# Retention attention with routed experts: where q, k and the weights are scaled and split

### What is the reference?

```python
def _attn_ref(q, k, v):
    scores = scale * np.matmul(q, k.transpose(0, 1, 3, 2))
    gamma = 1.0 - 2.0 ** (-5.0 - np.arange(H))
    rel = pos[:, None] - pos[None, :]
    Dmat = np.where(rel >= 0, gamma[:, None, None] ** rel[None, :, :], 0.0)
    return np.matmul(scores * Dmat[None], v)

# then, per token: e from argmax of x @ w_gate (or the previous token's e, by w_local),
#   out = p[e] * (relu(x @ w1[e]) @ w2[e])
# then: h = relu(x @ w_in); u, v = halves of h; out = (u * (w_spatial @ norm(v) + b)) @ w_out
```

### Which lines change?

q is no longer loaded to a buffer of its own and scaled by GpSimd. Two DMAs write it, unscaled, straight into the zero-padded blocks, of which there are now three; the decay of q is multiplied into the outputs by VectorE as it takes them out of PSUM, which ScalarE did before by a copy. k's decay, now one number a row and head, is multiplied in by ScalarE. All 16 pieces of `w_lo` are made by GpSimd, a whole piece at a time. The state sum has two PSUM banks, the scores two instead of three, and TensorE issues a step's state matmul ahead of the scores of two steps later. A pair's weights are loaded one pair earlier; the filling of `y_slots` comes earlier in the queue; the first four gathers of `x` are issued together. The core of the diff:

```diff
+QB = 3
...
-        score_ps = ps[0:R, 0:3, 0:2 * R]
...
+        score_ps = ps[0:R, 0:2, 0:2 * R]
...
+        state_ps = [ps[:, bank, 0:DH] for bank in (2, 6)]
...
-                sp.dma_start(q_in[:, u, :], q_t[ds(n, 1)].rearrange("a p s -> (a p) s")).then_inc(q_here[u], 16)
...
+                if n >= QB:
+                    sp.wait_ge(out_ready, steps_before(n + 1 - QB) + PRIME_OUT)
+                for h in range(2):
+                    d = slice(h * DH, (h + 1) * DH)
+                    sp.dma_start(q_blocks[d, n % QB, h, :], q_t[ds(n, 1)][:, d, :].rearrange("a p s -> (a p) s")).then_inc(q_here[n % QB], 16)
                 sp.wait_ge(out_ready, steps_before(n + 1))
                 sp.dma_start(k_in[:, hp, :], k_t[ds(n, 1)].rearrange("a p s -> (a p) s")).then_inc(k_here[hp], 16)
...
-                if n:
-                    weights_in(n - 1)
-            weights_in(NPAIRS - 1)
+                weights_in(n)
+            for t in range(SURE, TILES):
+                sp.dma_start(y_slots[t * P:(t + 1) * P, :], no_rows).then_inc(y_filled, 16)
...
+            def whole_lo(n, hi_made):
+                hi, lo = weights_of(n)
+                pool.wait_ge(hi_done, hi_made)
+                nc.gpsimd.tensor_tensor(lo, stage[:, n % HP, :], hi.bitcast(F32), ALU.subtract).then_inc(split_done, 1)
...
+            for n in range(2 * NP_E):
+                whole_lo(n, 2 * n + 2)
...
+            for t in range(4):
+                gather_x(t)
+            for t in range(4):
+                gathered(t)
...
-                pe.wait_ge(state_ready, (RN - 1) * n + c + 2)
+                pe.wait_ge(state_ready, (RN - 1) * n + c + 1)
                 for d in heads:
-                    mm = nc.tensor.matmul(state_ps[d, :], k_dec[:, hp % 2, c, d], v_in[:, hp, c, d])
...
+                    mm = nc.tensor.matmul(state_ps[c % 2][d, :], k_dec[:, hp % 2, c, d], v_in[:, hp, c, d])
...
+                if c < RN - 1:
+                    state_of(i, b2, hp, c)
...
+            def scale_k(n, h):
+                b, hp, u = n // HP, n % HP, n % 2
+                d = slice(h * DH, (h + 1) * DH)
+                act.wait_ge(kn_here[u], 16 * (n // 2 + 1))
+                act.wait_ge(out_ready, steps_before(n - 1) + PRIME_OUT)
+                ins = nc.scalar.mul(k_dec[:, u, :, d], kn_in[:, u, :, d], k_decay_c[:, 2 * hp + h:2 * hp + h + 1])
+                if h:
+                    ins.then_inc(k_scaled, 1)
+            act.sem_inc(k_scaled, 2)
+            act.wait_ge(inside_in, 16)
+            for h in range(2):
+                scale_k(0, h)
+            for n in range(NPAIRS):
+                if n + 1 < NPAIRS:
+                    for h in range(2):
+                        scale_k(n + 1, h)
+                if n:
                     rows_of(n - 1, 0)
                     rows_of(n - 1, 1)
-                if n and c >= 3:
-                    weights_hi(n - 1, c - 3)
+                for part in range(2):
+                    weights_hi(n, part, 2)
...
-                        in1=state_ps, op0=ALU.mult, op1=ALU.add).then_inc(state_ready, 1)
-            def weights_lo(n, part):
-                dve.wait_ge(hi_done, 2 * n + part + 1)
-                first = part * (PIECE // 2)
-                col = (n % NP_E) * PIECE + first
-                hi, lo = (w[:, n // NP_E, col:col + PIECE // 2] for w in (w_hi, w_lo))
-                nc.vector.tensor_tensor(lo, stage[:, n % HP, first:first + PIECE // 2], hi.bitcast(F32),
-                                        ALU.subtract).then_inc(split_done if part else held, 1)
...
+            def decay_out(i, b2, hp, c):
+                n = pair(i, b2, hp)
+                m, t = steps_before(n) + c, width(c)
+                dve.wait_ge(out_ready, m + 1 + PRIME_OUT)
+                if c == 0:
+                    if n >= 2:
+                        dve.wait_ge(turned, 2 * (n - 1))
+                    if n == 0:
+                        dve.wait_ge(q_decay_in, 16)
+                    if n == 1:
+                        dve.wait_ge(decays_rest_in, 16)
+                nc.vector.tensor_tensor(x_turned[:, n % 2, c * R:c * R + t], out_ps[:, m % 2, 0:t], q_decay_c[:, hp, 0:t],
+                                        ALU.mult).then_inc(out_copied, 1)
...
+                if m:
+                    decay_out(*STEPS[m - 1])
...
-                if c == 0 and n > 1:
-                    weights_lo(n - 2, 1)
-                if c == 4 and n:
-                    weights_lo(n - 1, 0)
-            weights_lo(NPAIRS - 2, 1)
```

More of the change, by code:

```diff
@@ L49, in decay_tables @@
     q_decay = (ofrow.T[:, :, None] ** (i + 1)[None, None, :]) * scale
-    k_decay = ofrow[None, :, :] ** (C - 1 - i)[:, None, None]
+    k_decay = gamma[None, :] ** (C - 1 - i)[:, None]
     s_decay = ofrow.T ** C
@@ L110, in build @@
     add_const("k_decay", kd_np)
-    K_END = rows_const.shape[1]
     add_const("s_decay", sd_np)
@@ L174, in build @@
     routing_from = cursor[0]
-    q_in = place("q_in", [P, 2, S], F32)
     k_in = place("k_in", [P, HP, S], F32)
@@ L178, in build @@
     v_in = place("v_in", [R, HP, RN, P], F32)
-    q_blocks = place("q_blocks", [P, 2, 2, S], F32)
+    q_blocks = place("q_blocks", [P, QB, 2, S], F32)
     k_dec = place("k_dec", [R, 2, RN - 1, P], F32)
@@ L288, in build @@
     q_decay_c = cc("q_decay").rearrange("r (a i) -> r a i", a=HP)
-    k_decay_c = cc("k_decay", R).rearrange("j (a r) -> j a r", a=HP)
+    k_decay_c = cc("k_decay", R)
     s_decay_c = cc("s_decay")
@@ L296, in build @@
         ps = ctx.enter_context(nc.psum_tensor("ps", [P, 8, BANK], F32))
-        score_ps = ps[0:R, 0:3, 0:2 * R]
+        score_ps = ps[0:R, 0:2, 0:2 * R]
         out_ps = ps[:, 3:5, 0:R]
         turn_ps = [ps[0:C, bank, 0:(NC // 2) * (P + G)].rearrange("p (c w) -> p c w", c=NC // 2) for bank in (5, 7)]
-        state_ps = ps[:, 6, 0:DH]
+        state_ps = [ps[:, bank, 0:DH] for bank in (2, 6)]
         q_decay_in = sem("q_decay_in")
-        k_decay_in = sem("k_decay_in")
         inside_in = sem("inside_in")
@@ L311, in build @@
         gate_in = sem("gate_in")
-        q_here = [sem(f"q_here{u}") for u in range(2)]
+        q_here = [sem(f"q_here{u}") for u in range(QB)]
         kn_here = [sem(f"kn_here{u}") for u in range(2)]
@@ L316, in build @@
         stage_in = [sem(f"stage_in{u}") for u in range(HP)]
-        first_q = sem("first_q")
-        first_k = sem("first_k")
-        q_scaled = sem("q_scaled")
         k_scaled = sem("k_scaled")
@@ L335, in build @@
         zeroed = sem("zeroed")
+        rest_zeroed = sem("rest_zeroed")
         v_zeroed = sem("v_zeroed")
@@ L414, in width, with hi_count @@
             return R if c < RN - 1 else REM
-        EARLY = 2
+        def hi_count(n):
+            return 2 * 2 * NP_E + n - 2 * NP_E + 1
         STEPS = [(i, b2, hp, c) for i in range(B // 2) for b2 in range(2) for hp in range(HP) for c in range(RN)]
[L419 to L427, removed]
         def hold(eng):
@@ L499, in weights_in @@
                 sp.dma_start(stage[:, hp, :].rearrange("p (k f) -> p k f", k=src.shape[1]), src).then_inc(stage_in[hp], 16)
-            sp.dma_start(consts[:, 0:R], consts_dram[:, P:P + R]).then_inc(q_decay_in, 16)
             PAIRS = [(i, half, hp) for i in range(B // 2) for half in range(2) for hp in range(HP)]
@@ L504, in _ @@
                 u = hp % 2
[L505 to L509, removed]
-                sp.dma_start(q_in[:, u, :], q_t[ds(n, 1)].rearrange("a p s -> (a p) s")).then_inc(q_here[u], 16)
+                if n >= QB:
[3 more added lines that the diff above has]
+                    sp.dma_start(q_blocks[d, n % QB, h, :], q_t[ds(n, 1)][:, d, :].rearrange("a p s -> (a p) s")).then_inc(q_here[n % QB], 16)
                 sp.wait_ge(out_ready, steps_before(n + 1))
                 sp.dma_start(k_in[:, hp, :], k_t[ds(n, 1)].rearrange("a p s -> (a p) s")).then_inc(k_here[hp], 16)
+                if n == 0:
+                    sp.dma_start(consts[:, 0:R], consts_dram[:, P:P + R]).then_inc(q_decay_in, 16)
                 sp.wait_ge(k_scaled, n + 1)
@@ L540, in _ @@
                              lists.rearrange("a (b s) -> b a s", b=B)[b + 1:b + 2, :, FULL:S]).then_inc(lists_in, 16)
-            for t in range(SURE, TILES):
-                sp.dma_start(y_slots[t * P:(t + 1) * P, :], no_rows).then_inc(y_filled, 16)
             with sp.Fori(2, E) as e:
@@ L581, in _, with weights_of @@
             pool.sem_inc(split_done, HP)
-            pool.sem_inc(k_scaled, 3)
+            def weights_of(n):
+                return (w[:, n // NP_E, n % NP_E * PIECE:(n % NP_E + 1) * PIECE] for w in (w_hi, w_lo))
+            def whole_lo(n, hi_made):
+                hi, lo = weights_of(n)
+                pool.wait_ge(hi_done, hi_made)
+                nc.gpsimd.tensor_tensor(lo, stage[:, n % HP, :], hi.bitcast(F32), ALU.subtract).then_inc(split_done, 1)
             nc.gpsimd.memset(lists_tok[:, :, :], 0.0).then_inc(slots_now, 1)
```

(117 more changed lines are left out.)

### What does the profiler show before the change?

One profiled execution on the slowest core, in us unless ns is written; L12 is line 12 of the kernel. 1 busy time (PEld: TensorE's weight loads), 2 busy tenths in 40 slices (PEclk: granted clock), 3 DMA queues, 4 the chain that ended last, 5 costly groups with the idle time before them and its releaser, 6 DMA issues.

```text
span 675.4 us, 13023 instructions
## 1 busy us (share of the span) xinstructions
PE 641.2 (95%) x4265; PEld 551.9 (82%) x4266; DVE 283.6 (42%) x574; ACT 196.7 (29%) x420; POOL 376.6 (56%) x257
## 2 busy tenths in 40 slices
PE   6888788899999999999999999999999999999997
PEld 5777677797888888888888888788998998998996
DVE  4666776682122333223323312345364176056040
ACT  1334433402122122222212222234523435144212
POOL 3776776056469999999999996988030020000000
PEclk9999999979999999999999999999999999999999
DMA  9988886217934444444444443342021011100102
GB/s 300 360 259 271 266 269 196 54 51 217 334 105 138 140 155 123 129 152 140 139 133 133 146 148 95 100 139 55 27 79 48 16 32 64 48 1 14 49 1 79
DMA packets 59829, 87.85 MB, mean 130 GB/s; under 512 B 5568, under 2 KB 33120, under 8 KB 59680
## 3 DMA queue, kind: packets, MB, share of 16 engines
q1 hardware_dynamic: 41504, 63.97, 30.0%
q0 software_dynamic: 3440, 11.27, 5.8%
q10 hardware_dynamic: 14848, 12.08, 5.6%
HBM read 71.30 MB, written 17.84 MB: 132 GB/s over the span
## 4 chain that ended last, share of the span: by engine, by line
PE 88%; DVE 5%; issue 3%; ACT 2%; DMA 1%; POOL 0%; DVEq 0%; ACTq 0%; SPq 0%; POOLq 0%
PE ps L878 33%; PE ps L868 22%; PE ps L748 4%; PE ps L799 4%; PE ps L915 3%; PE ps L875 3%; PE ps L879 3%; PE ps L784 2%; PE ps L866 2%; PE ps L869 2%; PE ps L778 2%; PE ps L723 2%; PE ps L896 1%; PE ps L764 1%; PE ps L1056 1%
## 5 line engine op out<-in xcount | busy, mean ns | idle before, releaser
L648 POOL TENSOR_TENSOR w_lo<-stage,w_hi 128x1024 f32 x48 | 115.3, 2402 | 8.0 <-POOL w_hi L646 8.0
L646 POOL TENSOR_TENSOR w_hi<-stage,zero 128x1024 f32 x48 | 92.4, 1926 | 5.8 <-issue 5.8
L868 PE MATMUL ps<-w_lo,w_hi 128*128 128x288 f32 (+1 forms) x252 | 86.0, 341 | 0.0
L424 POOL TENSOR_TENSOR q_blocks<-q_in,consts_sb 64x512 f32<-64x512 f32 (+2 forms) x61 | 57.4, 941 | 38.7 <-PE ps L784 31.8
L878 PE MATMUL ps<-w_lo,ht_hi 128*128 x184 | 72.8, 395 | 0.0
L878 PE MATMUL ps<-w_lo,xt_hi 128*128 x184 | 72.7, 395 | 0.0
L1472 DVE TENSOR_TENSOR xt_lo<-ps,xt_hi 128x512 fp32r<-128x512 f32 x25 | 17.3, 692 | 119.8 <-ACT xt_hi L1144 119.8
L868 PE MATMUL ps<-w_hi 128*128 128x288 f32 (+1 forms) x189 | 64.6, 342 | 0.0
L868 PE MATMUL ps<-w_hi,w_lo 128*128 128x288 f32 (+1 forms) x189 | 64.6, 342 | 0.0
L878 PE MATMUL ps<-w_hi,ht_hi 128*128 x161 | 63.7, 396 | 0.0
L878 PE MATMUL ps<-w_hi,ht_lo 128*128 x161 | 63.6, 395 | 0.0
(11 more groups left out here) (207 smaller groups left out, 1488.6 us busy)
## 6 DMA issues: line engine op xcount, KB each, us to landing
stage<-in_w SPq DMA_DIRECT2D x64, 512.0 KB, 3.6
y_slots<-y_sb ACTq DMA_DIRECT2D x24, 256.0 KB, 2.3
q_in<-in_q_t SPq DMA_DIRECT2D x16, 288.0 KB, 3.1
k_in<-in_k_t SPq DMA_DIRECT2D x16, 288.0 KB, 3.6
x_rows<-x_sb ACTq DMA_DIRECT2D x16, 288.0 KB, 5.3
kn_in<-in_k_n SPq DMA_DIRECT2D x16, 256.0 KB, 4.5
v_in<-in_v_n SPq DMA_DIRECT2D x16, 256.0 KB, 4.4
out<-out_sb SPq DMA_DIRECT2D x16, 256.0 KB, 2.0
```

The lines of the kernel that those rows point to most:

```text
L424: return eng.tensor_tensor(q_blocks[d, u, h, t].rearrange("p (c t) -> p c t", c=n), q_in[d, u, t].rearrange("p (c t) -> p c t", c=n), q_de ...
L646: nc.gpsimd.tensor_tensor(hi, stage[:, j % HP, :], zero[:, 0:1].broadcast_to([P, PIECE]), ALU.add).then_inc(hi_done, 1)
L648: nc.gpsimd.tensor_tensor(lo, stage[:, j % HP, :], hi.bitcast(F32), ALU.subtract).then_inc(split_done, 1)
L868: nc.tensor.matmul(to, *p, start=False, stop=False)
```

### How fast was the old version?

| | |
|---|---|
| median of 3 runs | 677.56 us (676.93 to 679.76) |
| the profiled execution | 677.39 us, span 675.4 us |
| busy, share of the span | TensorE 95%, its weight loads 82%, VectorE 42%, ScalarE 29%, GpSimd 56% |
| chain that ended last, by engine | PE 88%, DVE 5%, issue 3%, ACT 2%, DMA 1% |
| mean DMA rate | 130 GB/s |

### Faster or slower?

The kernel now needs 2.8% less time.

The changed kernel takes 658.96 us (656.52 to 660.78, 4 runs) against 677.28 us before on the same chip: a ratio of 0.972, 95% interval 0.968 to 0.976. The profiled execution took 658.43 us, span 656.6 us. The time lies in the predicted range and 3 us under the predicted 662.

A forecast was written before the change was run, and what follows sets the result against it. Attention was taken as bound by TensorE plus one wait a pair for VectorE's state copy. At most 17.9 us plus about 1, with 3 kept back, gave 677.5 - 15.5 = 662 us, 654 to 671 in 8 of 10 cases.

The forecast's parts named there:

- What bounds attention: Attention, 7.44 us a pair: TensorE busy about 6.1 us, the rest mostly one wait of state matmul L764, 17.9 us in all.
- Why the copy comes late: VectorE, in fixed order, first makes the lo weights, 1228 ns a half piece; the change takes 2.5 us a pair off it.
- Two banks for the state sum let TensorE run ahead: In attention, two PSUM banks for the state sum were to let TensorE run a step ahead of VectorE; no separate size.
- Output scaling on VectorE: Four 128x128 and one 128x64 product a pair, estimated at about 1.6 us; VectorE falls from some 5.6 to 4.8 us.
- The sum: At most 17.9 us saved, plus about 1 us at the end, 3 kept back: 677.5 - 15.5 = 662.
- TensorE's floor of 6.1 us a pair: TensorE's share of a 7.44 us pair in attention, from its busy 33.37 and 32.03 us of 40.
- The 3 us kept back for new waits: Held back from the saving for new waits in the tight exchange of TensorE and VectorE.
- about 1 us expected at the end of attention: Saving of about 1 us where copies queue behind weights at the end.
- The transfers as the way to slower: Loads start only when the third pair before is finished; waiting 0.5 us longer a pair would give 685; slower 0.05.

### Why was the prediction right, and where its reasons were not?

The main cause of the gain: in the kernel before, each pair of heads went once around a ring of three engines. TensorE turned the outputs; ScalarE copied the rows and an output and then made the hi half (the rounded part) of a weight piece; VectorE stood waiting for that half in its fixed order, made the lo half (the remainder), then the mask and the state copy; TensorE's state matmul waited for the copy. The ring took 7.44 us, and TensorE's own work takes 5.89. The change cuts the ring in two ways: GpSimd makes the lo weights, and the hi weights of a piece are made one pair earlier. Attention then runs at TensorE's pace.

That the wait in the ring was the cause is shown by the old kernel with nothing but the lo weights made one pair later: its time went to 0.9718 of the old kernel's, where the whole change gives 0.972, and its spacing to 6.08 us. The amount of work on VectorE is not it. With the lo weights a pair later, the two lo halves of a pair took 0.68 and 1.30 us; in the old kernel with GpSimd's scaling cut to a few columns they took only 0.69 us each, but still waited for the hi weights, and the spacing was 6.79 us.

Point by point:

- **What bounds attention: right.** The prediction took TensorE as the bound and the one wait a pair for VectorE's state copy as the loss, and added up 17.9 us of it. The gain between the second and the fifteenth pair was 19.5 us.
- **Why the copy comes late: half right.** The prediction blamed the length of VectorE's work on the lo weights, 2.5 us a pair. With that work put back on VectorE the changed kernel took 658.07 us, none of the gain lost: there the hi weights, made a pair earlier, were ready over 5 us ahead. What counted in the old kernel was that VectorE waited 0.62 us for ScalarE with the mask and state copy queued behind, and that the half it then made took 1.34 us instead of 0.68 beside GpSimd's scaling of q. With the scaling cut to a few columns, and the wait left, the spacing was 6.79 us: 0.65 of the 1.55 us a pair is the stretched half. The remaining 0.90 goes with the wait and the rest of the ring; a kernel with the wait away and the half stretched in full was not run. Nor does a run show what moving the lo weights off VectorE is worth by itself in the old kernel. The trace row of the lo weights held the clue: beside 36.8 us of work it has 9.8 us of idle time, ended by ScalarE's hi weights, and the prediction used only the work. The forecast time did not hang on the reason, since the sum takes away the whole wait, whatever makes it; that the time came out right is therefore no proof of it. The prediction also did not count the earlier hi weights, which kept the gain when the lo weights were put back; so far as the gain rests on them, it was luck.
- **Two banks for the state sum let TensorE run ahead: wrong.** Alone they made the old kernel slower (680.23 against 677.46 us, ratio 1.0034, 1.0019 to 1.005), and the changed kernel without them took 657.03 us. In the old kernel with the banks TensorE waited just as long, up to 1.3 us, for the mask, which stands before the state copy on VectorE.
- **Output scaling on VectorE: about right.** The scaling of the outputs, moved to VectorE, takes 284 ns for a 128x128 block, so some 1.35 us a pair with the short one (4 x 0.284 + 0.214), where 1.6 had been estimated; no engine waits for it from 60 to 100 us. VectorE's total of 5.6 us a pair before and 4.8 after adds up single durations, which overlap; the busy time of the stretch from 60 to 100 us gives 28.09 / 40 x 7.44 = 5.2 us before and 25.03 / 40 x 5.89 = 3.7 us after.
- **The sum.** Its terms, 17.9 and about 1 less 3, make 15.9 us, where it took 15.5; 18.3 were saved. TensorE's floor of 6.1 us a pair, read from its busy time, was too high, and the pair came out at 5.89. A busy engine is not yet an engine at its pace: the old kernel with the lo weights made later took 6.08 us a pair with TensorE busy 39.96 us of 40, and where its extra 0.2 us lies was not traced. The 3 us kept back for new waits were not needed in the steady part. Against that, about 1 us expected at the end of attention did not come (from the outputs of the last pair but one to the experts it was 28.84 us before and 29.04 after), and the second pair took 25.97 - 18.21 = 7.76 us, 1.9 over the later ones, so that nothing was gained at the start.
- **The transfers as the way to slower: only at the start.** The fear was that a pair waits for its loads. The rate went from 264 to 352 GB/s, and the load of k that the scores use took 6.3 us to land in the median instead of 3.6. From 60 to 100 us TensorE waited for none of them; ScalarE did, 14.6 us in all, for the copy of k that it scales, at no cost in time. In the second pair a wait of this kind reached TensorE.

The late second pair of the changed kernel is the same pattern once more. ScalarE stood idle 4.23 us until a load of k had landed, to scale k for the third pair; the row copies of the first pair stood behind; VectorE waited 1.79 us for these, to add the logits, with a mask behind; and TensorE waited 1.30 us for the mask:

```profile
21.42 0.91 ACT L1106 ACTIVATE k_dec<-kn_in,consts_sb 128x256 f32<-128x256 f32 x2 [4.23 <-DMA kn_in<-in_k_n]
```

```profile
23.14 0.19 DVE L1293 COPY logits<-x_sb 96x54 f32<-96x54 f32 x1 [1.79 <-ACT x_sb L1085]
```

```profile
24.11 0.65 PE L732 MATMUL ps<-q_blocks,k_in 128*64 128x256 f32 x4 [1.30 <-DVE probs L1269]
```

Left open: why that load is late. In the first 40 us these loads of k took 6.9 us to land in the median, and 5.7 in the old kernel; whether the weights' load, now ahead of the next pair's inputs in the queue, is to blame was not tried.

### What carries over to other kernels?

Where a tuned loop has one short wait per turn, follow the chain of waits from one turn to the next: if it passes through several engines and comes back, the sum of the ring is the period, even though each engine on it has idle time. Look in each in-order engine for the instruction of side work that waits for another engine while urgent work stands behind it; making that side work later, so that it never waits, costs a few lines and was worth 2.8% here, as much as the whole change. Moving the side work to an engine where nothing urgent stands behind it, or making what it waits for earlier, cuts the same link.

### What did the runs show of the hardware?

A VectorE subtraction with both operands in SBUF, 128x512, took 0.68 us with GpSimd idle and 1.28 to 1.34 us where it started beside GpSimd's products of 64x512. Both lengths stand side by side in one pair of the old kernel with the lo weights made later: the half that started 0.34 us before GpSimd's product took 0.68 us, the one that started inside GpSimd's work 1.30 us. The Trainium skill, on the page "SBUF — State Buffer", section "Who interferes with whom", says that a VectorE instruction with two SBUF inputs contends with a GpSimd instruction that reads SBUF, and that one with at most one SBUF input, outside VectorE's two-port performance modes, does not. This trace agrees: in the kernel before, the mask, which reads PSUM and one SBUF operand, took 0.41 us at 66.96 us, with GpSimd idle, and 0.41 us at 69.26 us, inside GpSimd's scaling (67.51 to 71.57 us).
